# Value matmuls behind each round of transposes, in an attention and two-layer feed-forward kernel

## What was changed

In each slot the range of key tiles from `PV_AT` is cut into as many pieces as the slot has rounds, with integer division, and each piece that holds a tile is issued behind its round, instead of the whole range behind all rounds. The pieces of a slot with three rounds and five tiles hold 1, 2 and 2; of one with five rounds and four tiles, 0, 1, 1, 1 and 1. The order of the matmuls in a group, the number of instructions and the programs of the other engines stay as they were. The waits at the head of a value group move with its first piece.

```diff
--- before.py
+++ after.py
@@ -457,13 +457,14 @@
                 def slot(p, i):
                     if exists(p, "s"):
                         scores(p, i)
-                    for at, (what, pair, n) in enumerate(slot_rounds(p, i), ROUND_AT[i]):
+                    back, hd, half, begin, end = PV_AT[i]
+                    rounds = slot_rounds(p, i)
+                    cuts = [begin + (end - begin) * n // len(rounds) for n in range(len(rounds) + 1)]
+                    for n_round, (what, pair, n) in enumerate(rounds):
                         if exists(pair, what):
-                            turn(p, what, pair, n, at)
-                    if i in PV_AT:
-                        back, hd, half, begin, end = PV_AT[i]
-                        if exists(p - back, "o"):
-                            weighted(p - back, hd, half, begin, end)
+                            turn(p, what, pair, n, ROUND_AT[i] + n_round)
+                        if exists(p - back, "o") and cuts[n_round] < cuts[n_round + 1]:
+                            weighted(p - back, hd, half, cuts[n_round], cuts[n_round + 1])
 
                 phases(pe, slot)
 
```

## The program it belongs to

```python
# q, k, v: (4, 8, 1152, 64); two feed-forward layers 512 -> 2048 -> 512 on 2304 tokens; all float32
q_pool = q.reshape(B, H, S // 2, 2, D).mean(axis=3)
scores = (1 / np.sqrt(D)) * np.matmul(q_pool, k.transpose(0, 1, 3, 2))
attn = np.exp(scores - np.max(scores, axis=-1, keepdims=True))
attn = attn / (np.sum(attn, axis=-1, keepdims=True) + 1e-09)
x = np.matmul(attn, v)                        # then to (B * S/2, H * D)
h = x @ w_in;  x = (h * np.cos(h)) @ w_out
h = x @ w_in2; g = np.where(h > 0, h, np.exp(np.minimum(h, 0)) - 1)
out = g @ w_out2
```

## Baseline

| what | value |
|---|---|
| time, median of 2 runs | 1401.19 us (1401.08 to 1401.31) |
| span of the profiled execution | 1397.9 us |
| PE (TensorE matmul) busy | 1345.6 us, 96% |
| PEld (TensorE weight load) busy | 1275.7 us, 91% |
| DVE (VectorE) busy | 964.2 us, 69% |
| ACT (ScalarE) busy | 806.3 us, 58% |
| POOL (GpSimd) busy | 583.7 us, 42% |
| PE, score matmuls, L398 | x960, 193.2 us, mean 339 ns |
| PE, transposes of probabilities, L412 | x1296, 189.0 us, mean 280 ns |
| PE, value matmuls, high and low, L450 | x576 each, 169.0 and 156.9 us, mean 316 and 295 ns |

### Profiler output for the unedited kernel

The page is one execution under the profiler, slowest core; times in us unless marked ns, Lnnn a source line. Parts: engine busy times, 40 slices in busy tenths (PEclk is TensorE's granted clock), DMA queues, the critical chain, the costliest instruction groups (busy, mean ns, idle before and its releaser), DMA issues.

```text
span 1397.9 us, 26075 instructions
## 1 busy us (share of the span) xinstructions
PE 1345.6 (96%) x8336; PEld 1275.7 (91%) x8336; DVE 964.2 (69%) x2004; ACT 806.3 (58%) x1665; POOL 583.7 (42%) x594
## 2 busy tenths in 40 slices
PE   6999999999999998799999999999999999999998
PEld 5999999999999997789999999998899999999997
DVE  5888888888888886798676777789534343433433
ACT  6989999899998896555343444455423232222322
POOL 5777777777777763672111111157311111111110
PEclk9999999999999999999999999999999999999999
DMA  3111111112111110330000000033000000000000
GB/s 119 52 51 51 51 51 53 57 51 58 52 51 51 51 47 1 106 98 23 1 0 0 0 0 0 0 91 109 28 1 23 1 23 0 23 0 23 0 23 23
DMA packets 52329, 50.34 MB, mean 36 GB/s; under 512 B 2880, under 2 KB 37696, under 8 KB 52288
## 3 DMA queue, kind: packets, MB, share of 16 engines
q1 hardware_dynamic: 52288, 49.82, 12.6%
HBM read 45.09 MB, written 4.72 MB: 36 GB/s over the span
## 4 chain that ended last, share of the span: by engine, by line
PE 49%; DVE 8%; POOL 1%; issue 1%; ACT 0%; POOLq 0%; DVEq 0%
PE y_ps L843 25%; PE h_ps L820 25%; DVE act_out L1011 3%; DVE act_out L1018 2%; POOL arg L793 1%; DVE act_out L1004 1%; DVE arg L993 1%; DVE act_out L1026 1%; ACT w_in_hi L955 0%; DVE x_lo L986 0%; POOL w_out_lo L778 0%; ACT L914 0%; DVE g_lo L1036 0%; POOL w_in_lo L778 0%; DVE stage L886 0%
## 5 line engine op out<-in xcount | busy, mean ns | idle before, releaser
L820 PE MATMUL h_ps<-x_hi,w_in_hi 128*128 128x384 f32 x768 | 259.1, 337 | 5.0 <-DVE x_lo L986 5.0
L820 PE MATMUL h_ps<-x_hi,w_in_lo 128*128 128x384 f32 x768 | 258.9, 337 | 0.0
L820 PE MATMUL h_ps<-x_lo,w_in_hi 128*128 128x384 f32 x768 | 258.4, 337 | 0.0
L367 POOL TENSOR_SCALAR probs<-probs,exp_inv 128x1152 f32<-128x1152 f32 x144 | 178.1, 1237 | 159.9 <-DVE exp_inv L561 159.9
L928 ACT ACTIVATE g_hi<-act_out 128x384 fp32r<-128x384 f32 x192 | 100.8, 525 | 245.4 <-DVE act_out L1026 204.8
L569 DVE TENSOR_SCALAR_CACHE_REDUCE probs<-score_ps 128x1152 f32<-128x1152 f32 x144 | 195.5, 1358 | 61.0 <-PE score_ps L398 57.8
L578 DVE TENSOR_TENSOR probs_lo<-ring_ps,probs_hi 128x384 fp32r<-128x384 f32 x432 | 223.3, 549 | 13.5 <-ACT probs_hi L479 10.7
L998 DVE TENSOR_SCALAR arg<-h_ps 128x384 f32<-128x384 f32 x96 | 53.5, 558 | 235.8 <-PE h_ps L820 235.8
L479 ACT ACTIVATE probs_hi<-ring_ps 128x384 fp32r<-128x384 f32 x432 | 192.2, 501 | 34.6 <-PE ring_ps L412 31.9
L412 PE MATMUL ring_ps<-ident,probs 128*128 128x128 f32 x1296 | 189.0, 280 | 13.5 <-POOL probs L367 10.1
L398 PE MATMUL score_ps<-k_t,q_t 128*128 128x384 f32 x960 | 193.2, 339 | 2.6 <-DVE probs L569 1.9
(11 more groups left out here) (69 smaller groups left out, 2747.1 us busy)
## 6 DMA issues: line engine op xcount, KB each, us to landing
k_raw<-in_k_dram SPq DMA_DIRECT2D x32, 288.0 KB, 2.8
q_raw<-in_q_dram SPq DMA_DIRECT2D x16, 576.0 KB, 4.4
v_raw<-in_v_dram SPq DMA_DIRECT2D x32, 288.0 KB, 2.8
stage<-in_moe_w_in_dram SPq DMA_DIRECT2D x32, 256.0 KB, 3.0
stage<-in_moe_w_out_dram SPq DMA_DIRECT2D x32, 256.0 KB, 2.6
out_dram<-stage SPq DMA_DIRECT2D x12, 192.0 KB, 2.1
out_dram<-stage SPq DMA_DIRECT2D x12, 128.0 KB, 2.3
out_dram<-stage SPq DMA_DIRECT2D x12, 64.0 KB, 1.8
```

What stands on the lines that cost most here:

```text
L367: nc.gpsimd.tensor_scalar(probs[:, r, :], probs[:, r, :], exp_inv[:, r:r + 1], 1.0, ALU.mult, ALU.mult).then_inc(probs_made, 1)
L820: last = nc.tensor.matmul(h_ps[:, j % HR, 0:TB], w_in[w][:, c, j * P:(j + 1) * P], x_split[x][:, c, :], start=(i == 0), stop=(i == len(ste ...
```

## Timing with the edit

New time over old: 1.0376, so slower.

The changed kernel takes 1453.86 us (1453.67 to 1454.05) against 1401.19 us, a ratio of 1.0376 with a 95% interval of 1.0346 to 1.0406: slower by 52.7 us. The predicted range, 1387 to 1422 us, did not hold it. The profiled execution's span grew from 1397.9 to 1451.9 us. The first weight load of the feed-forward layers comes at 562.1 us before and 617.0 us after, so the whole loss lies in the attention stage.

A forecast was written before the change was run, and what follows sets the result against it. The prediction took TensorE to bound the attention stage. A 5 us gain from spreading the rounds against a 5 us cost from late exponentials, with switches free, summed to about zero: 1402 us, between 1387 and 1422 us.

The forecast's parts named there:

- TensorE bounds the stage: Attention stage: TensorE is busy 98.11 us of 100 at full granted clock, VectorE and ScalarE 87 and 90.
- Switches between transposes and value matmuls cost about nothing: TensorE, attention: 22 more switches each way a pair; into value matmuls about nothing, the way back unseen and taken as nothing.
- The work between two such points stays the same, so this wait stays: Transposes ahead of a slot's first round: most of some 30 us idle, waiting for late normalised probabilities, stays.
- Late rounds delay ScalarE: Last round up to 0.4 us later, exponentials behind it; 0.1 us in about three slots of 16 pairs costs 5 us.
- The rival: Attention: switches back, or probabilities held up, at 0.1 us each add 35 us, giving 1436 us; chance of over 2% slower 0.11.
- The gain of 5 us from spreading the rounds: Attention: spread rounds give ScalarE and VectorE time to empty the four ring banks, cutting TensorE's idle time; 5 us allowed.

## Afterwards

### Why the prediction was wrong

The main cause of the 52.7 us is that value pieces were put ahead of transposes in slots where they must wait for ScalarE to copy out the sums of the last group, and that ScalarE's copy is late there, later still with the change. Two comparisons show it. With the copy placed ahead of the exponentials in ScalarE's program, the change cost nothing on balance: 1411.84 us with it, 1412.84 us without it (that place of the copy costs 12 us by itself). With the copy at its old place it cost 52.7 us. And in the kernel before, with every matmul at its old place and only the wait for this copy moved behind the first rounds, the time was 1423.4 us, 22 us slower.

**TensorE bounds the stage: right.** It was busy 98.11 us of 100 before. But that also meant that any wait put into it would show in full.

**Switches between transposes and value matmuls cost about nothing: right.** The change makes 22 more of them each way a pair. In the trace the load steps around a piece are 0.11 and 0.14 us, close to those within a block (0.11, then 0.13 us), and in slot 4, which has three pieces in place of one block and no new wait, the slot lasts 4.14 us against 4.13. With the copy moved ahead of the exponentials in both kernels, slots 4 and 8 last 4.13 and 3.67 us with pieces and 4.13 and 3.68 us with blocks.

**"The work between two such points stays the same, so this wait stays": the step that failed.** It counted the work between two starts of transposes and looked only at the wait for the probabilities. It left out the wait that moves with the first piece of a value group, for the copy of `o_ps`. In the kernel before this copy ended 0.9 us ahead of the first value load of slot 1, but after the k round behind which the piece was to go; the slack could be read from the timeline. In the changed kernel TensorE idles 1.17, 0.84 and 0.21 us there in slots 1, 8 and 5 of each pair: 2.2 us x 16 = 35 us of the loss lie in this wait.

**Late rounds delay ScalarE, allowed 0.1 us in three slots, 5 us: right in kind, far too small.** The last round was to reach ScalarE up to 0.4 us later; in slot 0 its last weight load comes 3.26 us after the slot's start, in place of 2.41 us: 0.85 us later, because it now stands behind three of the slot's four tiles. Behind it the exponentials of slot 0 started 0.55 us later against the next slot's start (0.44 us behind it, from 0.11 us ahead of it), and the copy behind them ended 2.49 us into slot 1 in place of 1.95. (The 20.9 us from which the prediction took ScalarE's slack is all of the idle time ahead of these copies; 19.0 us of it were put down to transposes; the argument is the same.) With blocks kept in the four slots where a group begins and pieces in the other five, 22.5 us were still lost, in waits for ring banks and for copies behind the same queue. The reverse, pieces only in those four slots, lost 40.7 us. The sum, 63 us, is more than 52.7, so the loss can't be split cleanly into the wait's place and the copy's lateness: they cover each other.

**The rival, 35 us from switches back or from probabilities held up: its size was too small and its mechanism mostly another.** The switches are free. Probabilities did come later at one place: slot 3's transposes waited 1.12 us in place of 0.27, 0.85 us x 16 = 14 us. This was a knock-on: VectorE's sum of the two copied parts of `o_ps` ran into a GpSimd instruction and took 1.46 us in place of 0.57, and the drain, the inverse and GpSimd's product stand behind it. With the sum moved behind the drain this wait shrank to 0.64 us, but a wait of 0.76 us for the copy appeared behind it, and slots 2 and 3 together lasted as long as before, 8.27 us. The time rose to 1460.1 us, since in slots 5 and 7 the moved sum delayed the probabilities.

**The gain of 5 us from spreading the rounds: not seen in the time.** The two small waits for ring banks late in slots 1 and 2 (0.13 and 0.14 us a pair before, 4 us in all) are gone in the changed kernel, but it lost far more elsewhere. The gain can be seen where the copy is early: slot 1 then lasts 4.03 us with pieces, 0.11 us less than in the kernel before.

What stays open: how much of the 52.7 us belongs to the wait's place and how much to the late copy, since they overlap. The changed kernel with early copies still ends 11 us over the kernel before. Its trace places this: the first transposes of slots 0, 3 and 6 wait 0.20, 0.24 and 0.21 us longer than before, each time until 0.12 to 0.13 us after GpSimd's product has ended, and 0.65 us x 16 = 10 us. So the prediction's rival, probabilities held up, is what is left there; no run isolated what makes the product late.

### What to carry to other kernels

When work is moved earlier in an in-order engine's program, list every wait that moves with it, and read from the timeline of before when each releaser finishes against the new place, not the old one. Work that must wait should not stand ahead of work that is ready: the first piece of an accumulation group inherits the wait for the bank's last reader. The Trainium skill, page PSUM — Partial Sum Buffer, section Engine vs sequencer instructions, says that ScalarE's queue is a strict FIFO and that matmuls start in program order; the trace agrees, with transposes held 1.12 us behind a piece that wasn't ready, and a copy held behind exponentials. If pieces are spread, the reader's copy has to be put where it is early enough, and the cost of that in the reader's own queue (12 us on the kernel before) belongs in the sum.

### What the runs showed of the hardware

A VectorE sum with both operands in SBUF, 64x288 float32, took 0.44 to 0.46 us in all 55 cases of the first 560 us of the kernel with the sum behind the drain, where no GpSimd instruction ran beside it. In the kernel before, 61 such sums started while a GpSimd instruction was running; each ended 0.29 to 0.31 us after that instruction, whatever its start, and took 0.55 to 0.93 us. In the changed kernel it took 1.46 us when it started 0.29 us after a GpSimd instruction of 1.43 us with two SBUF operands, and ended 0.32 us after it, as if it had waited for it to finish. So the 0.57 us of slot 2 before the change were not undisturbed either: the sum ended 0.30 us after GpSimd's product. Which instruction starts first is decided by a few tenths of a microsecond, so a small delay upstream becomes one of 0.9 us. The instruction that comes second can be GpSimd's: its two-operand instruction took 1.62 us in slot 2 of the kernel before, where it started 0.23 us after the sum, and 1.43 us where it started first. Drains from PSUM beside GpSimd instructions took 1.33 to 1.36 us.
